# A fused mLSTM and two-layer MLP kernel: where the first units' gates, scales and weights are worked on

## What was changed

Unit 1's scales come back from DRAM by two DMAs instead of by matmuls and a copy. The first subtraction on the input gates goes from VectorE to GpSimd. In the prelude VectorE writes unit 0's outputs before the second gate scan, and the order of its later steps differs; GpSimd's work for the second half of the gates (`second_rates`, `second_inputs`) stands later. In the row, units from the third on are normalised by VectorE (`normalised`, in the bank) and no longer by GpSimd (`gated`). The column turns of slots 0 and 6 are together in slot 1. SyncE issues the inputs of unit 4 before the third late piece of `w_in`, and there are more filler matmuls (`WARM`) between the prelude's last steps.

```diff
-WARM = (5, 3, 4, 5, 3)
+WARM = (5, 4, 6, 8, 3)
...
             load_raw_in(w1i, 2)
+            load_unit(0, 4)
             load_raw_in(w1i, 3)
-            load_unit(0, 4)
...
-                if row.starts(0, i) and i == 0:
+                if row.starts(0, i) and i == 1:
                     pe.wait_ge(gate_exp, 4)
+                    pe.wait_ge(xT_done, TILES)
+                    turn_columns(i_s, 0, 0)
                     turn_columns(i_s, 0, 1)
                     turn_columns(f_s, 1, 1)
-                if row.starts(0, i) and i == 6:
-                    pe.wait_ge(cols_done, 3)
-                    turn_columns(i_s, 0, 0)
...
-            pe.wait_ge(dx_done, 1)
-            spread_scales(1)
             unit_carried(0, 0)
...
-            first_scales(0)
+            first_scales()
             first_state()
+            load_scales(1)
             load_scales(2)
             first_decays(1)
-            first_scales(1)
...
             def first_columns():
-                tt(i, i, m_s[0], ALU.subtract).then_inc(i_step, 1)
...
             def by_gate(b, c):
-                return not first(b, c) or c < 2
+                return isinstance(b, int) and unit(b, c) < 2
...
                 if u := row.unit(i, READ):
                     normaliser(*u)
+                    normalised(*u)
...
             state(0, 2)
+            outputs(0, 0)
             gate_decays(1)
-            outputs(0, 0)
             normaliser(0, 1)
             sigmoid(0, 2, 0)
             outputs(0, 1)
             sigmoid(0, 2, 1)
+            x_lo(0, 0, xT[:, 0])
             normaliser(0, 2)
             normalised(0, 2)
-            x_lo(0, 0, xT[:, 0])
+            x_lo(0, 1, xT[:, 0])
             outputs(0, 2)
-            x_lo(0, 1, xT[:, 0])
...
+            first_inputs()
             own_heads()
...
             def unit_masks(b, c):
                 own_state(b, c)
-                gated(b, c)
...
             first_keys(2)
-            second_rates()
             first_scaled(1)
             own_state(0, 1)
+            gated(0, 0)
+            second_rates()
+            first_scaled(2)
+            own_state(0, 2)
+            gated(0, 1)
+            split_in_lo(0)
             second_inputs()
-            first_scaled(2)
-            gated(0, 0)
-            own_state(0, 2)
-            split_in_lo(0)
-            gated(0, 1)
             second_columns()
```

More of the change, by code:

```diff
@@ L236, in decays_loaded @@
         def decays_loaded(b, c):
-            return (b * (CHUNKS // BUFS) + c // BUFS) * DECAY_DMAS * 16 + (DECAY_DMAS // 2 * 16 if c % BUFS == 2 else 0)
+            return (b * (CHUNKS // BUFS) + c // BUFS) * DECAY_DMAS * 16 + (DECAY_DMAS // 2 * 16 if c % BUFS else 0)
         def late(b, c):
@@ L514, in unit_banks @@
             return (s_bank, h_bank, acc[0:2])[c] if first(b, c) else s_bank
-        def scale_bank(c):
-            return (h_bank[0], acc[0])[c]
         def columns_at(k, half):
@@ L534, in unit_scores @@
                 if first(b, c) and c == 2:
-                    pe.wait_ge(eG_done, 2)
                     pe.wait_ge(dx_done, 2)
@@ L722, in spread_keys, with spread_scales @@
                 last.then_inc(bc_done, 1)
-            def spread_scales(c):
+            def spread_scales():
                 for g in range(GROUPS):
-                    last = nc.tensor.matmul(scale_bank(c)[0:ROWS, g * CHUNK:(g + 1) * CHUNK], pairs[:, g, :],
-                                            keep_all[:, c * CHUNK:(c + 1) * CHUNK], start=True, stop=True)
+                    last = nc.tensor.matmul(h_bank[0][0:ROWS, g * CHUNK:(g + 1) * CHUNK], pairs[:, g, :], keep_all[:, 0:CHUNK],
+                                            start=True, stop=True)
                 last.then_inc(eG_spread, 1)
@@ L745, in _ @@
             pe.wait_ge(pairs_done, 1)
-            spread_scales(0)
+            spread_scales()
             unit_state(0, 0)
@@ L791, in first_decays, with first_scales @@
                 nc.scalar.activation(D[:, c, :, :].rearrange("p h t -> p (h t)"), acc[c][:, :], ACT.Exp).then_inc(dx_done, 1)
-            def first_scales(c):
-                act.wait_ge(eG_spread, c + 1)
-                copy(eG_b[0:ROWS, c, :, :].rearrange("p g t -> p (g t)"), scale_bank(c)[0:ROWS, :]).then_inc(eG_done, 1)
+            def first_scales():
+                act.wait_ge(eG_spread, 1)
+                copy(eG_b[0:ROWS, 0, :, :].rearrange("p g t -> p (g t)"), h_bank[0][0:ROWS, :]).then_inc(eG_done, 1)
             def store_scales():
@@ L817, in column_copy @@
             def column_copy(k, half):
-                act.wait_ge(cols_T, 1 if (k, half) == (1, 0) else 3 if half else 4)
+                act.wait_ge(cols_T, 1 if (k, half) == (1, 0) else 4)
                 n, at = TILES * SUBS, columns_at(k, half)
@@ L934, in slot @@
                         copy(x2[:, t, 0:DM], acc[t][:, 0:DM]).then_inc(acc_read, 1)
-                if row.starts(0, i) and i == 0:
+                if row.starts(0, i) and i == 1:
+                    column_copy(0, 0)
                     column_copy(0, 1)
                     column_copy(1, 1)
-                if row.starts(0, i) and i == 6:
-                    column_copy(0, 0)
                 if (u := row.unit(i, TURN)) and i % FT < FT - 1:
@@ L1011, in _ @@
                 nc.vector.memset(i_all[r, :], 0.0).then_inc(blank_done, 1)
-                nc.vector.memset(keep_all[r, 0:2 * CHUNK], 0.0).then_inc(blank_done, 1)
+                nc.vector.memset(keep_all[r, 0:CHUNK], 0.0).then_inc(blank_done, 1)
             def gate_maxima(k):
@@ L1122, in outputs @@
                 if by_gate(b, c):
-                    dve.wait_ge(gated_done, unit(b, c) + first(b, c))
+                    dve.wait_ge(gated_done, unit(b, c) + 1)
                 else:
-                    dve.wait_ge(normed_done, 1)
-                    dve.wait_ge(sig_done, 2 * unit(b, c) + 2)
+                    dve.wait_ge(normed_done, unit(b, c) - 1)
+                dve.wait_ge(sig_done, 2 * unit(b, c) + 2)
                 gate = o_s[:, c % BUFS, :].rearrange("p (h d) -> p h d", h=HEADS)
@@ L1142, in state @@
                 if first(b, c):
-                    if c < 2:
-                        dve.wait_ge(eG_done, c + 1)
+                    if c == 0:
+                        dve.wait_ge(eG_done, 1)
                     else:
@@ L1374, in gated @@
                 nc.gpsimd.tensor_tensor(o, o, nrm[:, c % 2, :].unsqueeze(2).to_broadcast([P, HEADS, HD]), ALU.mult).then_inc(gated_done, 1)
+            def first_inputs():
+                i = i_s[:, half_cols(0)]
+                pool.wait_ge(max0_done, 1)
+                nc.gpsimd.tensor_tensor(i, i, m_s[0], ALU.subtract).then_inc(i_step, 1)
             def batch_columns(b):
-                pool.wait_ge(cols_done, 4)
                 nc.gpsimd.tensor_copy(colb[:, :, :, :], cols[:, :, :, bass.ds(b * SIDE, SIDE)]).then_inc(colb_done, 1)
@@ L1384, in first_columns @@
                 c = slice(half * TILES * SUBS, (half + 1) * TILES * SUBS)
-                pool.wait_ge(cols_done, 2 * half + 1)
+                pool.wait_ge(cols_done, 3 * half + 1)
                 k = slice(1 - half, 2)
@@ L1390, in first_scaled @@
             def first_scaled(c):
-                if c < 2:
-                    pool.wait_ge(eG_done, c + 1)
+                if c == 0:
+                    pool.wait_ge(eG_done, 1)
                 else:
```

## The program it belongs to

```python
# 4 batches, 8 heads, 768 steps, head size 40
m_new = np.maximum(f_gate[:, :, t] + m, i_gate[:, :, t])
f_stab = np.exp(f_gate[:, :, t] + m - m_new)
i_stab = np.exp(i_gate[:, :, t] - m_new)
C = f_stab[:, :, None, None] * C + i_stab[:, :, None, None] * np.einsum('bhd,bhe->bhde', vt, kt)
n = f_stab[:, :, None] * n + i_stab[:, :, None] * kt
h_tilde = np.einsum('bhde,bhe->bhd', C, qt)
denom = np.maximum(np.abs(np.einsum('bhd,bhd->bh', n, qt)[:, :, None]), 1.0)
y[:, :, t] = o * h_tilde / denom          # o = sigmoid(o_gate)
...
x = y as [3072, 320]
h = x @ w_in;  x = np.maximum(0.01 * h, h) @ w_out      # w_in 320 x 2048, w_out 2048 x 320
h = x @ w2_in; out = (h * np.cos(h)) @ w2_out
```

## Baseline

| what | number |
|---|---|
| time, median of 3 | 838.69 us |
| profiled execution, and its span | 840.17 us, 838.4 us |
| busy: TensorE, VectorE, ScalarE, GpSimd | 818.4, 636.8, 465.1, 339.6 us |
| granted TensorE clock over the span | 0.989 |
| first `first_product` begins | 36.76 us |
| `spread_scales(1)` on TensorE and its copy on ScalarE | 1.10 and 0.59 us |
| ScalarE's two issues of `load_scales(2)` | 0.86 us |
| `normalised`, two VectorE operations | 0.56 us |
| `gated`, one GpSimd operation | 0.72 us |
| `outputs(0, 0)` begins, loads of unit 3 are issued from | 28.19 us, 29.07 us |
| wait of unit 3's state products for GpSimd's `Cm`, longest | 2.5 us |

### Its profile

One profiled execution on the slowest core, in us unless ns is written; L12 is line 12 of the kernel. 1 busy time (PEld: TensorE's weight loads), 2 busy tenths in 40 slices (PEclk: granted clock), 3 DMA queues, 4 the chain that ended last, 5 costly groups with the idle time before them and its releaser, 6 DMA issues.

```text
span 838.4 us, 18237 instructions
## 1 busy us (share of the span) xinstructions
PE 818.4 (98%) x6939; PEld 787.9 (94%) x6939; DVE 636.8 (76%) x1377; ACT 465.1 (55%) x1033; POOL 339.6 (41%) x350
## 2 busy tenths in 40 slices
PE   8789999999999999999999999999999999999997
PEld 6679899999999999999999999999999999999997
DVE  7778678677677776777754488888888888888886
ACT  5245343433443434334436687767677767777776
POOL 5755634344333333443315643333333333333332
PEclk9989999999999999999999999999999999999999
DMA  8494433322334333226023320302020202020000
GB/s 262 130 249 129 151 84 93 125 78 80 125 104 128 124 81 125 78 78 194 2 90 100 106 102 2 118 2 72 1 72 1 72 1 71 1 72 1 17 8 25
DMA packets 37292, 70.26 MB, mean 84 GB/s; under 512 B 3544, under 2 KB 24408, under 8 KB 37208
## 3 DMA queue, kind: packets, MB, share of 16 engines
q1 hardware_dynamic: 36708, 68.86, 26.5%
q10 hardware_dynamic: 500, 0.26, 0.1%
HBM read 57.11 MB, written 11.99 MB: 82 GB/s over the span
## 4 chain that ended last, share of the span: by engine, by line
PE 90%; DVE 5%; ACT 2%; DMA 1%; issue 1%; SPq 1%; POOL 1%; DVEq 0%; POOLq 0%; ACTq 0%
PE h L621 31%; PE acc L633 13%; PE acc L635 13%; PE acc L634 12%; PE s L621 10%; PE x L599 2%; PE s L579 2%; PE s L563 2%; PE s L591 2%; PE s L544 1%; DMA raw_out<-w1o 1%; DVE g_lo L1180 1%; DVE C L1161 1%; DVE t_f L1037 1%; DMA e_dram<-r_f 0%
## 5 line engine op out<-in xcount | busy, mean ns | idle before, releaser
L621 PE MATMUL h<-xT,w_in 128*128 128x384 f32 x1536 | 307.8, 342 | 0.7 <-DVE xT L1172 0.7
L621 PEld LDWEIGHTS h<-xT,w_in 128*128 128x128 f32 x1536 | 267.8, 189 | 3.8 <-DVE xT L1172 0.9
L777 ACT ACTIVATE t_f<-h 128x384 f32<-128x384 f32 x192 | 94.1, 490 | 294.5 <-PE h L621 294.4
L633 PE MATMUL acc<-w_out,g_hi 128*128 128x320 f32 x768 | 242.7, 316 | 2.1 <-POOL g_lo L1519 1.7
L635 PE MATMUL acc<-w_out,g_lo 128*128 128x320 f32 x768 | 237.9, 310 | 0.0
L634 PE MATMUL acc<-w_out,g_hi 128*128 128x320 f32 x768 | 236.7, 308 | 0.0
L1519 POOL TENSOR_TENSOR g_lo<-g_f,g_hi 128x384 fp32r<-128x384 f32 x127 | 130.0, 1023 | 212.1 <-ACT g_hi L777 212.1
L1193 DVE TENSOR_TENSOR g_f<-h,t_f 128x384 f32<-128x384 f32 x128 | 71.2, 556 | 109.2 <-ACT t_f L777 109.1
L633 PEld LDWEIGHTS acc<-w_out,g_hi 128*128 128x128 f32 x768 | 144.9, 189 | 4.6 <-POOL g_lo L1519 1.9
L634 PEld LDWEIGHTS acc<-w_out,g_hi 128*128 128x128 f32 x768 | 145.1, 189 | 0.0
L635 PEld LDWEIGHTS acc<-w_out,g_lo 128*128 128x128 f32 x768 | 144.7, 188 | 0.0
(11 more groups left out here) (150 smaller groups left out, 797.6 us busy)
## 6 DMA issues: line engine op xcount, KB each, us to landing
qk_s<-qk SPq DMA_DIRECT2D x24, 512.0 KB, 3.8
kvo_s<-kvo SPq DMA_DIRECT2D x24, 484.0 KB, 5.2
x_dram<-stage SPq DMA_DIRECT2D x8, 960.0 KB, 5.5
xT<-x_dram SPq DMA_DIRECT2D x8, 960.0 KB, 4.9
D<-g_dram SPq DMA_DIRECT2D x42, 128.0 KB
qe<-q SPq DMA_DIRECT2D x24, 160.0 KB, 5.5
out<-x SPq DMA_DIRECT2D x24, 160.0 KB, 1.8
eG_b<-e_dram SPq DMA_DIRECT2D x42, 80.0 KB
```

The lines of the kernel that those rows point to most:

```text
L621: last = nc.tensor.matmul(bank[:, 0:BLOCK], w(a), x[:, k, :], start=(n == 0), stop=(n == 7))
L633: nc.tensor.matmul(acc[t][:, 0:DM], g_hi[:, s, r], w_out[:, 0, j, :], start=(j == 0), stop=False)
L777: copy = lambda o, i, **k: nc.scalar.activation(o, i, ACT.Copy, **k)
```

## Measured

Slower: a run takes 1.1% more time than it did.

The changed kernel took 847.26 us (median; 846.74 to 849.14), the kernel before 838.32 us in the same comparison. The ratio is 1.0107, 95% interval 1.0084 to 1.0131: slower by 1.1%, outside the range that was given and on the other side. The profiled execution of the changed kernel took 845.68 us (span 844.0 us), that of the kernel before 840.17 us, so the two traces show 5.5 us of a difference whose medians are 8.9 us apart; what follows explains the part that the traces show.

What follows compares the result with a forecast made beforehand. TensorE, busy for 269.53 of 270 us from 160 us on, left only the prelude and first block before 110 us to count. Winning 1.5 us of idle time and 1.2 us of clock: 838.7 - 2.7 = 836.0 us, range 831.5 to 841.0.

Steps and rivals of the forecast that it cites:

- From 160 us on nothing can gain.: Row from 160 us: TensorE is busy for 269.53 of 270 us at full clock, so no gain is possible there.
- The added 0.56 us vanishes in VectorE's idle time before `g_f`.: Row: normalising adds 0.56 us a unit to VectorE, which stands 65.7 us before `g_f` waiting for ScalarE; expected to vanish.
- the path to the first product: Prelude: hardly moves; VectorE gains about 0.6 us before unit 1's outputs and loses 0.7 us to the earlier `x_lo`.
- about 0.1 us left from the scales: Prelude: dropping scale matmuls saves TensorE 1.10 us; two more DMA issues (0.86 us) delay ScalarE's decays, leaving about 0.1 us.
- The gain in the first block: First block: earlier loads and a shorter scale store bring unit 4 and weights some 2 us earlier; 2.7 us won.
- Its first link: Prelude: unit 0's outputs, now ahead of the scan, come some 3.5 us earlier, and with them the loads of unit 3.
- The strongest way to the other side: First block: later columns delay unit 3; the 2.66 us stall grows 2 us, low clock 1 us longer: 841.5 us; no separate chance.

## Looking back

### Why the prediction was wrong

**The main cause.** The loss comes from taking the multiplication by the normaliser off GpSimd in the row, and not from putting it on VectorE. With that multiplication back on GpSimd and all other parts of the change kept, the kernel took 839.7 us against 838.7 us for the kernel before; the changed kernel took 847.3 us. With both engines multiplying it took 840.1 us, with neither 847.8 us. So VectorE's added 0.56 us a unit costs some tenths at most, and GpSimd's missing 0.72 us costs about 7.6 us, of which the traces show 5.6 us. GpSimd's multiplication, with its wait for the normaliser, set the time at which it started on the next unit. Without it GpSimd starts earlier, its scaling of the queries (1.28 us) is in flight when VectorE comes to `g_lo`, the low part of the MLP's activations, and this takes 1.28 us instead of 0.55 us. VectorE writes the unit's outputs only after it, and TensorE's turn of the unit waits for them by 0.3 us. The lag grows by 0.33 us a unit on average, 5.6 us in 17 units; TensorE's listed waits for the outputs cover 3.8 us of it.

**"From 160 us on nothing can gain."** Right as said, but it was read as "nothing can happen". A stretch in which TensorE is busy for 269.53 of 270 us has nothing to win and everything to lose: it became 266.89 us. A saturated stretch should have been asked which waits are nearly on the path; the turn came 0.34 us after the outputs' end there (282.76 and 283.10 us in unit 15), so a delay of the outputs by more than that would show, and they came 0.7 us later after their matmuls.

**"The added 0.56 us vanishes in VectorE's idle time before `g_f`."** This is the step that failed, though its arithmetic was right: the kernel in which both multiply proves that the work vanishes. The step looked at the engine that receives the work and not at the one that loses it. It took GpSimd, 41% busy, to be without effect when relieved: the sum has no term for it, and no reason why not. One row of the kernel before held the hint: the second gate scan, which the prediction put at 3.83 us "beside a busy GpSimd", takes 0.94 us for the first half of the gates, with nothing in flight on GpSimd.

**The prelude.** The prediction saw the path to the first product hardly move (0.6 us won and 0.7 us lost on VectorE, and about 0.1 us left from the scales, where its own terms, 1.10 less 0.86 us, leave 0.24 us). In fact the first product began at 39.65 us instead of 36.76 us. The term that was mis-sized is the way of unit 1's scales through DRAM: it was counted as 0.86 us of issue, but the load took 6.03 us from issue on beside the loads of units and weights (the 16 DMA engines were 92% busy up to 20 us, 88% in the kernel before), so the scales were there at 20.3 us, and the matmuls and the copy had had them at 16.45 us. TensorE then idled for 3.1 us before unit 2's state products. The granted clock of TensorE fell to 0.63 in 20 to 30 us and 0.69 in 30 to 40 us, a mix of its levels 1.2 and 2.4 GHz, after this idling (the state products then took 1.39 us instead of 0.81 us); in the kernel before it was 0.94 and 0.89 there.

**The gain in the first block.** It was forecast as 2.7 us, by this chain: unit 0's outputs 3.5 us earlier, with them the loads of unit 3, then a shorter store of the second scales, then unit 4 and the weight pieces some 2 us earlier. Its first link failed. SyncE issues the loads of unit 3 behind the store of the second scan's result, and the change puts the scan behind the outputs; with unit 1's scales late as well, the outputs came 1.4 us earlier, but the scan ended 1.4 us later, and the loads were issued at 30.22 us instead of 29.07 us. The store was shorter, 2.75 us instead of 3.92 us (about 2 us had been expected), but began 2.6 us later, and the weight pieces behind unit 4 were issued from 43.46 us on instead of 42.15 us. The late start was indeed absorbed, since the first block waits for weights in either kernel: ScalarE stood until 50.6 us for a piece of `w_out` before, and until 51.7 us for a piece of `w_in` after. From 60 to 70 us the clock is now 0.99 and was 0.68. So unit 3 is 3.5 us late and unit 4 only 0.25 us, but nothing is won: with the multiplication back on GpSimd the rest of the change came to a ratio of 1.0004, interval 0.9987 to 1.0021.

**The strongest way to the other side** was named as later column turns and a longer stall in the first block, 841.5 us. That was not the way to the loss. Unit 3's decays did become the last wait, as named, but what TensorE waited for unit 3 did not grow: 0.96 us for the decays and 2.51 us for the masked state before, 3.47 us for the decays alone after. Between 50 and 60 us its idle time rose from 2.66 to 3.47 us, as the whole wait now lies there, and by unit 6 nothing of it is left (the changed kernel is 0.04 us ahead).

**What is shown and what is not.** That GpSimd's freed time costs is shown by the four combinations of who multiplies, in the times and in the traces (behind the kernel before from unit 6 to unit 23 each trace with GpSimd multiplying loses 0.0 us, and each without it, nothing else in the row being changed, 5.6 us). That the loss goes through the outputs behind the low part is shown by the kernel with the outputs ahead of it: TensorE's waits for them vanish, the lag no longer grows, and it took 842.8 us instead of 847.3 us. This is half of the loss by the times; the other 3.9 us above the kernel before have no explanation, though its granted clock was 0.986 to 0.990 in the seven executions and 0.990 to 0.998 in those of the kernel before. That a pause until the normaliser is not enough is shown by the kernel in which GpSimd waits without multiplying, 854.0 us; that the reason is the operation in flight is read from its trace, where the low part takes 1.23 us behind the mask. No run shows what the remaining 3.4 us between the loss by the medians (8.9 us) and by the traces (5.5 us) are. Not settled either: moving the multiplication from GpSimd to VectorE alone, in the kernel before, took 845.2 us, 2.1 us less than the whole change, while the rest alone costs 1.0 us or nothing; whether the two add up, or this is the scatter between executions (838.9 to 843.7 us within one kernel), was not tried.

### What to carry to other kernels

When work is taken off an engine that is far from full, ask what that engine will now do instead and when: in an ordered queue a removed operation moves all that follows it, here onto the one operation of a neighbour that it can hold up. Here it was worth nothing to take a wait and 0.72 us of work off GpSimd; its operations were better placed where VectorE's two-input operations are not due, and it also helped, by 4.5 us of 8.9, to let what TensorE waits for go ahead of those in VectorE's order. When loads are to come earlier, read what stands ahead of them in the issuing engine's order. And a stretch that is busy for 269.53 of 270 us is to be searched for what may break it, not passed over.

### What the runs showed of the hardware

VectorE's `g_lo` (both inputs in SBUF) took 0.55 us when nothing was in flight on GpSimd (287.06 us in the changed kernel), and otherwise, in three places, ended 0.41 to 0.43 us after the end of the GpSimd operation in flight: 285.61 after 285.18 us, 282.09 after 281.68 us, 288.39 after 287.98 us. The Trainium skill, "SBUF — State Buffer", section "Who interferes with whom", says that a VectorE instruction with two SBUF inputs contends with a GpSimd instruction that reads SBUF, and that issue order decides who blocks. The traces agree in these places, for either order: where `g_lo` came second it was the longer one, and in the kernel in which GpSimd only waits, `kw` (287.94 us) came behind a waiting `g_lo` and took 1.04 us instead of 0.71 us. They show the other side too: `g_f`, with one input in PSUM, took 0.56 us in both kernels, under GpSimd's `kw` and `qe` as well.

What happens at a seam between two GpSimd operations does not come out as one rule. The `g_lo` that was issued at 280.15 us stood behind `Cm`, which ended at 280.67 us; the next GpSimd operation followed at once (280.63 us in the trace), and `g_lo` did not come between but ended only after that one too, in 1.94 us. The gate scan of the kernel before, issued at 24.35 us, likewise stood behind two GpSimd operations without a gap (one to 25.68, one from 25.65 to 27.44 us) and ended at 28.26 us. At the seam of 281.62 to 281.76 us in the kernel before, where it had just been issued, `g_lo` did come between. So it did in the kernel in which GpSimd only waits, although there was no gap: the mask ended at 287.98 us, `kw` began at 287.94 us, `g_lo` ended at 288.39 us, and `kw` was the one that was held up (mean 1039 instead of 722 ns in 17 units). So beside a GpSimd without gaps a waiting VectorE operation can stand behind more than one operation; which of the two goes first at a seam is open.

A small store and a small load through DRAM, 48 KB and 80 KB, took 6.16 and 6.03 us where the 16 DMA engines were 92% busy (0 to 20 us). The store of the second half took 3.92 us in the kernel before, issued 1.7 us behind the first load of unit 3, and 2.75 us in the changed one, issued 3.2 us behind it.
